# Linear attention with column-tiled products and a dense running state, and two reorderings at the start of the dense layer

## The edit

In attention, the k-v product of a chunk, four products of 128 by 128 (a pair of heads with itself and with each other), becomes eight products of 64 by 64, one for each head, whose outputs lie in the upper or the lower half of the partitions. The product of scores and v is split over the 128 steps of the output in two halves of 64. The sum of state and k-v product holds only the heads' own blocks, so it has half the columns; VectorE multiplies it by the decay of a chunk into a new tile `carry`, and ScalarE copies that in two instructions (one for each half of the partitions) to the tile that TensorE reads. TensorE makes the scores-times-v product of a chunk before the state product. Behind attention, where no extra tile is used, the rows of group 0 are loaded once tile 6's first layer is done and turned ahead of tile 7's second layer, and the copies of unit (1,0) wait for the second half of unit 1 of group 0 and no longer for unit 2.

```diff
-        state_sum = sb("state_sum", [P, PAIRS, 2, D])
+        state_sum = sb("state_sum", [P, PAIRS, D])
+        carry = sb("carry", [P, PAIRS, D])
...
+        def half(g):
+            return slice(g * SLOT, (g + 1) * SLOT)
+
+        def sums(ap):
+            return ap[:, 0:PAIRS * SLOT].rearrange("p (q d) -> p q d", q=PAIRS)[:, :, 0:D]
...
                 if c == 0:
-                    nc.vector.tensor_copy(state_sum[:], slots(ps_kv)).then_inc(sum_ready, 1)
+                    nc.vector.tensor_copy(state_sum[:], sums(ps_kv)).then_inc(sum_ready, 1)
                 else:
-                    nc.vector.tensor_tensor(state_sum[:], slots(ps_kv), state[:, c % 2, :, :, 0:D], ALU.add).then_inc(sum_ready, 1)
+                    dve.wait_ge(carry_ready, carried(b, c - 1))
+                    nc.vector.tensor_tensor(state_sum[:], sums(ps_kv), carry[:], ALU.add).then_inc(sum_ready, 1)
+                dve.wait_ge(sum_ready, carried(b, c))
+                nc.vector.tensor_tensor(carry[:], state_sum[:], w_pow[:, POW - 1, :].unsqueeze(2).to_broadcast([P, PAIRS, D]),
+                                        ALU.mult).then_inc(carry_ready, 1)
...
             def next_state(b, c):
-                act.wait_ge(sum_ready, carried(b, c))
-                act.wait_ge(state_read, carried(b, c - 2))
-                for q in range(PAIRS):
-                    for g in range(2):
-                        depth = slice(g * SLOT, (g + 1) * SLOT)
-                        ins = nc.scalar.activation(state[depth, (c + 1) % 2, q, g, 0:D], state_sum[depth, q, g, :], ACT.Copy,
-                                                   scale=w_pow[depth, POW - 1, q:q + 1])
+                act.wait_ge(carry_ready, carried(b, c))
+                act.wait_ge(y_done, done(b * NC + c - 1))
+                for g in range(2):
+                    ins = nc.scalar.activation(state[half(g), (c + 1) % 2, :, g, 0:D], carry[half(g)], ACT.Copy)
                 ins.then_inc(state_ready, 1)
...
                 for q in range(PAIRS):
-                    cols = slice(q * P, (q + 1) * P)
-                    mm = nc.tensor.matmul(ps_kv[:, cols], k_dec[:, c % 2, q, :, :].rearrange("p g d -> p (g d)"),
-                                          v_in[:, n, cols], start=True, stop=True)
+                    for g in range(2):
+                        h = 2 * q + g
+                        mm = nc.tensor.matmul(ps_kv[half(g), q * SLOT:(q + 1) * SLOT], k_dec[:, c % 2, q, g, :],
+                                              v_in[:, n, h * SLOT:(h + 1) * SLOT], start=True, stop=True)
...
             def from_chunk(b, c):
...
-                        mm = nc.tensor.matmul(ps_y[:, cols], att[:, c % 2, g, q * P:(q + 1) * P], v_in[:, n, cols],
-                                              start=(c == 0 and g == 0 and q == 0), stop=(g == 1 and q == PAIRS - 1),
-                                              skip_group_check=True)
+                        for t in range(2):
+                            mm = nc.tensor.matmul(ps_y[half(t), cols], att[:, c % 2, g, q * P + t * SLOT:q * P + (t + 1) * SLOT],
+                                                  v_in[:, n, cols], start=(g == 0 and q == 0),
+                                                  stop=(c == 0 and g == 1 and q == PAIRS - 1), skip_group_check=True)
+                if c == 0:
+                    mm.then_inc(y_done, 1)
...
                         chunk_kv(b, c)
                     elif not last:
                         scores(b + 1, 0)
+                    from_chunk(b, c)
...
                         from_state(b, c)
                     elif not first:
                         turn_x(b - 1, NC - 1)
-                    from_chunk(b, c)
...
-                sp.wait_ge(h_done[NHB - 1], n_used + 2)
-                sp.sem_inc(sp_go, 1)
+                sp.wait_ge(h_done[NHB - 1], now(E - 2))
                 load_rows(0)
...
                 def copies(g, q, parts=range(UF)):
-                    if isinstance(g, int) and g == 0:
+                    if isinstance(g, int) and g == 1 and q == 0:
+                        act.wait_ge(g_ready, half_g(1, 1))
+                    elif isinstance(g, int) and g == 0:
...
-                down(E - 1, 0)
...
-                turn_rows(0)
+                with pe.If(n_used > E):
+                    for h in range(2):
+                        down(E - 1, h)
...
+                    turn_rows(0)
                 with pe.If(n_used < E + 1):
-                    down(E - 1, 1)
+                    for j in range(KT):
+                        pe.wait_ge(h_split[j], now(E - 1))
+                    turn_rows(0)
+                    for h in range(2):
+                        down(E - 1, h)
```

More of the change, by code:

```diff
@@ L282, in build @@
         sum_ready = tile_sem("sum_ready")
+        carry_ready = tile_sem("carry_ready")
         state_ready = tile_sem("state_ready")
-        state_read = tile_sem("state_read")
         y_done = tile_sem("y_done")
@@ L1123, in from_chunk, with from_state @@
                         cols = slice(h * SLOT, (h + 1) * SLOT)
-                        mm = nc.tensor.matmul(ps_y[:, cols], att[:, c % 2, g, q * P:(q + 1) * P], v_in[:, n, cols],
-                                              start=(c == 0 and g == 0 and q == 0), stop=(g == 1 and q == PAIRS - 1),
-                                              skip_group_check=True)
+                        for t in range(2):
[4 more added lines that the diff above has]
+                    mm.then_inc(y_done, 1)
+            def from_state(b, c):
+                pe.wait_ge(state_ready, carried(b, c - 1))
+                for q in range(PAIRS):
+                    cols = slice(q * P, (q + 1) * P)
+                    mm = nc.tensor.matmul(ps_y[:, cols], rT[:, c % 3, cols],
+                                          state[:, c % 2, q].rearrange("p g d -> p (g d)"),
+                                          start=False, stop=(q == PAIRS - 1), skip_group_check=True)
                 mm.then_inc(y_done, 1)
@@ L1342, in _ @@
                                 x_tile(sp, t, par, row)
+                    sp.wait_ge(h_done[NHB - 1], n_used + 2)
+                    sp.sem_inc(sp_go, 1)
                 def load_rows(g):
@@ L1554, in _ @@
                 inverse(0, 3)
-                with act.Fori(1, NG - 1) as g:
+                for q in range(NQ):
+                    one_unit(1, q, False)
+                with act.Fori(2, NG - 1) as g:
                     for q in range(NQ):
@@ L1633, in _ @@
                 rows_of(E - 1)
[L1634 to L1646, removed]
                 def rows_low(g):
@@ L1761, in one_unit @@
                         finish(g, q - 1) if q else finish(g - 1, NQ - 1)
-                rows_low(0)
-                next_ids(0)
+                with dve.If(n_used > E):
+                    for h in range(2):
+                        weigh(E - 1, h)
+                    with dve.Fori(E, E + MORE, 2) as t0:
+                        for par in range(2):
+                            t = t0 + par
+                            with dve.If(t < n_used):
+                                x_low(t)
+                                w1_to_low(dve, t, par)
+                                low_halves(t)
+                                rows_of(t)
+                                for h in range(2):
+                                    weigh(t, h)
+                    rows_low(0)
+                    next_ids(0)
                 with dve.If(n_used < E + 1):
-                    weigh(E - 1, 1)
+                    rows_low(0)
+                    next_ids(0)
+                    for h in range(2):
+                        weigh(E - 1, h)
                 cap(0, 0)
@@ L1885, in _ @@
                 up(E - 1, 1)
-                down(E - 1, 0)
-                with pe.If(n_used > E):
-                    down(E - 1, 1)
[L1889 to L1896, removed]
                 def turn_rows(g):
@@ L1979, in one_group @@
                             second(g - 1, q + NQ - 2)
-                turn_rows(0)
-                with pe.If(n_used < E + 1):
-                    down(E - 1, 1)
+                with pe.If(n_used > E):
+                    for h in range(2):
+                        down(E - 1, h)
+                    with pe.Fori(E, E + MORE, 2) as t0:
+                        for par in range(2):
+                            t = t0 + par
+                            with pe.If(t < n_used):
+                                turn_tile(t, par)
+                                up(t, par)
+                                for h in range(2):
+                                    down(t, h)
+                    turn_rows(0)
+                with pe.If(n_used < E + 1):
+                    for j in range(KT):
+                        pe.wait_ge(h_split[j], now(E - 1))
+                    turn_rows(0)
+                    for h in range(2):
+                        down(E - 1, h)
                 pe.wait_ge(both_split, PIECES)
```

## The computation

```python
# 1. attention: 4 sequences, 8 heads, 768 steps, head size 48
for t in range(S):
    cur = einsum('bhd,bhe->bhde', u * k_t, v_t)
    y[:, :, t] = einsum('bhd,bhde->bhe', r_t, state + cur)
    state = w[..., None] * state + einsum('bhd,bhe->bhde', k_t, v_t)
# 2. routed layer: 3072 rows of 384, 8 experts, width 1024
do = x @ w_skip > 0
e_idx, gate_w = argmax(x[do] @ w_gate), softmax(...)[e_idx]
x[do] += gate_w * (relu(x[do] @ w1[e]) @ w2[e])        # e = e_idx of each row
# 3. dense layer, width 2048
h = x @ w_in
g = h * tanh(log1p(exp(h)))
out = g @ w_out
```

## The kernel as it stood

| | |
|---|---|
| time, median of three runs | 735.36 us (733.36 to 737.96) |
| profiled execution | 737.69 us, its span 735.9 us |
| TensorE busy | 691.5 us (94% of the span), mean granted clock 0.981 |
| VectorE, ScalarE, GpSimd busy | 515.8, 476.4, 186.0 us |
| chain that ended last | PE 82%, DVE 6%, issue 4%, ACT 3% |
| stretch 40 to 60 us (attention), busy of 20 us | PE 20.00, DVE 16.09, ACT 15.73, POOL 11.43 |
| stretch 120 to 140 us (attention) | PE 20.00, DVE 17.02, ACT 17.16, POOL 14.66 |
| stretch 160 to 180 us (rows to experts) | PE 8.40, DVE 15.76, ACT 3.93 |
| stretch 300 to 320 us (tile 7, group 0) | PE 16.49, DVE 10.97, ACT 4.21 |
| stretch 360 to 380 us (group 0) | PE 17.52, DVE 18.70, ACT 16.99 |

### Its profile

The page is one execution under the profiler, slowest core; times in us unless marked ns, Lnnn a source line. Parts: engine busy times, 40 slices in busy tenths (PEclk is TensorE's granted clock), DMA queues, the critical chain, the costliest instruction groups (busy, mean ns, idle before and its releaser), DMA issues.

```text
span 735.9 us, 11952 instructions
## 1 busy us (share of the span) xinstructions
PE 691.5 (94%) x4424; PEld 643.8 (87%) x4424; DVE 515.8 (70%) x605; ACT 476.4 (65%) x776; POOL 186.0 (25%) x173
## 2 busy tenths in 40 slices
PE   4999999946999999899989999999999999999994
PEld 4999989946999999788879999999999999999994
DVE  6778797848666666727786777767667777777682
ACT  2779787951666556346885776666676667766652
POOL 6546687740233223600000300020030003000202
PEclk9999999977999999999999999999999999999997
DMA  9877978426588876210010110011000101000101
GB/s 300 262 261 291 338 252 308 138 103 216 187 280 282 275 259 227 73 50 1 0 44 1 43 32 12 0 43 43 0 32 11 43 0 43 0 1 1 43 1 43
DMA packets 36817, 83.45 MB, mean 113 GB/s; under 512 B 4074, under 2 KB 19580, under 8 KB 36770
## 3 DMA queue, kind: packets, MB, share of 16 engines
q1 hardware_dynamic: 31728, 70.85, 28.3%
q0 software_dynamic: 4096, 11.77, 4.2%
q10 hardware_dynamic: 946, 0.21, 0.3%
HBM read 67.89 MB, written 15.79 MB: 114 GB/s over the span
## 4 chain that ended last, share of the span: by engine, by line
PE 82%; DVE 6%; issue 4%; ACT 3%; POOL 2%; DMA 2%; POOLq 0%; DVEq 0%; SPq 0%; ACTq 0%
PE ps_h L1913 8%; PE ps_h L1915 8%; PE ps_h L1914 8%; PE ps_y L1124 4%; PE ps_out L1931 4%; PE ps_out L1930 4%; PE ps_out L1929 4%; PE ps_att L1088 3%; PE ps_out L1860 3%; PE ps_out L1862 3%; PE ps_out L1861 3%; PE ps_kv L1100 2%; PE ps_h L1847 2%; PE ps_h L1846 2%; PE ps_h L1845 2%
## 5 line engine op out<-in xcount | busy, mean ns | idle before, releaser
L1402 POOL DMA_INDIRECT out_rows<-res,ids x24 | 35.0, 1458 | 377.4 <-ACT res L1493 332.8
L1913 PE MATMUL ps_h<-x_hi,both_hi 128*128 128x512 f32 x288 | 112.6, 391 | 0.0
L1915 PE MATMUL ps_h<-x_hi,both_lo 128*128 128x512 f32 x288 | 112.4, 390 | 0.0
L1914 PE MATMUL ps_h<-x_lo,both_hi 128*128 128x512 f32 x288 | 112.0, 389 | 0.0
L1516 ACT ACTIVATE h<-ps_h 128x512 f32<-128x512 f32 x92 | 53.7, 599 | 71.0 <-PE ps_h L1915 70.0
L1744 DVE SCALAR_TENSOR_TENSOR n<-e 128x2048 f32<-128x2048 f32 x24 | 55.0, 2292 | 40.2 <-ACT e L1520 40.2
L1740 DVE TENSOR_SCALAR e<-h 128x2048 f32<-128x2048 f32 x23 | 28.2, 1228 | 65.9 <-ACT h L1516 65.9
L1520 ACT ACTIVATE e<-e 128x2048 f32<-128x2048 f32 x24 | 46.0, 1916 | 29.3 <-DVE e L1740 29.3
L1915 PEld LDWEIGHTS ps_h<-x_hi,both_lo 128*128 128x128 f32 x288 | 54.0, 188 | 11.8
L1914 PEld LDWEIGHTS ps_h<-x_lo,both_hi 128*128 128x128 f32 x288 | 54.1, 188 | 10.5
L1913 PEld LDWEIGHTS ps_h<-x_hi,both_hi 128*128 128x128 f32 x288 | 54.1, 188 | 10.4
(11 more groups left out here) (265 smaller groups left out, 1894.8 us busy)
## 6 DMA issues: line engine op xcount, KB each, us to landing
turned_in<-in_turned_rk SPq DMA_DIRECT2D x24, 512.0 KB, 5.1
w_raw<-in_moe_w SPq DMA_DIRECT2D x8, 1536.0 KB, 8.9
w_in<-in_moe_w SPq DMA_DIRECT2D x8, 1536.0 KB, 6.8
rk_in<-in_rows_rk SPq DMA_DIRECT2D x24, 384.0 KB, 4.7
v_in<-in_rows_v SPq DMA_DIRECT2D x24, 256.0 KB, 5.7
both_raw<-in_w_pieces SPq DMA_DIRECT2D x8, 768.0 KB, 4.9
x<-sorted_rows SPq DMA_DIRECT2D x6, 772.0 KB, 4.4
sorted_rows<-y_tok SPq DMA_DIRECT2D x8, 386.0 KB, 5.8
```

Of the source, the lines that this page charges most:

```text
L1913: nc.tensor.matmul(ps_h2[f][:], win_hi[:, j, cols], x2_hi[:, j, :], start=(j == 0), stop=False)
L1914: nc.tensor.matmul(ps_h2[f][:], win_hi[:, j, cols], x2_lo[:, j, :], start=False, stop=False)
L1915: mm = nc.tensor.matmul(ps_h2[f][:], win_lo[:, j, cols], x2_hi[:, j, :], start=False, stop=(j == KT - 1))
```

## A guess before measuring

TensorE was taken to pace attention before the change and VectorE after it. From 735.4 us, 9 us for attention and 2 us for tile 7, group 0 and unit (1,0) gave 724.4; predicted 724.5 us, range 717 to 732.

## Measured

The kernel now needs 0.52% more time.

| | before | after |
|---|---|---|
| median of 20 runs | 734.82 us (729.94 to 740.01) | 738.37 us (734.33 to 741.74) |
| ratio, 95% interval | | 1.0052 (1.0033 to 1.0071) |
| profiled execution, its span | 737.69 us, 735.9 us | 735.88 us, 734.1 us |

The change makes the kernel 0.5% slower, 3.6 us by the medians; 724.5 us was forecast. The profiled execution of after is 2.5 us faster than its median and that of before 2.9 us slower than its own. So the two spans stand in the wrong order, and the traces serve for causes while the ratios serve for sizes.

The account below looks back on a forecast made before the run.

Parts of the forecast that it names:

- The saving on TensorE: In attention, column halves overlap like the scores' row halves, about 68 ns a pair, taking 1.15 us from a chunk's TensorE work.
- VectorE becomes the pace, at 5.45 us a chunk: In attention, VectorE replaces TensorE as the pace; a chunk gains 0.4 us on 23 chunks, 9 us.
- The state recurrence adds no wait: In attention, the chunk product moves ahead of the state product, so the state recurrence has time; no wait added.
- Group 0's rows turned ahead of tile 7's second layer, 2 us gained: Behind attention, covers part of the 2.3 us ahead of the first wide layer; 2 us together with unit (1,0)'s copies.
- Unit (1,0)'s earlier copies: In group 0, they shorten the 2.0 us wait for g_lo; 2 us together with turning group 0's rows earlier.
- The way to the other side: In attention, column halves run one after another, k-v product unchanged: 10 us more, 743 us; slower by over 1% had chance 0.05.

## Review

### Why the prediction was wrong

The cause of the measured outcome, first. The forecast gain came from attention, and it did not come: TensorE worked 26.7 us less there, and the pace stayed at 5.8 us a chunk, because VectorE and GpSimd, whose work on a chunk reaches TensorE as the decayed k and r, were together almost as slow as that already and became slower when pushed together; how far late rows hold them up is open. What made the kernel slower than before is small and lies in two places: with the change to attention alone it took 1.0026 of before (1.0005 to 1.0047), with the reorderings around expert tile 7 and group 0 alone 1.0023 (1.0003 to 1.0042), with both 1.0052 (1.0033 to 1.0071). At tile 7 the cause is seen: two short idle times of TensorE became one of 3.4 us, and its clock was at half behind it. In attention the cause of the last quarter of a per cent is open.

**The saving on TensorE: right.** The prediction took the 68 ns of a score product on half of the array for the products on halves of its columns and expected 1.15 us less a chunk. TensorE worked 26.7 us less in attention, 1.1 us a chunk: the scores-times-v product went from 1.73 to 0.96 us and the k-v product from 1.09 to 0.69, where 0.55 was expected. The Trainium skill, page "TensorE: Matmul & The Clock Gate", section "Part 3: Packing small matmuls — row/col tiling", treats products on distinct column groups as concurrent; the trace agrees.

**VectorE becomes the pace, at 5.45 us a chunk: the step that failed.** The prediction let a chunk fall from 5.86 to 5.45 us, 9 us in all. It stayed at 5.8: from the first masking of scores to the last, 23 chunks later, took 132.9 us before and 132.6 us after. VectorE's work was summed from its durations before, with 0.65 us for the new sum and carry, and room for waits was guessed. The sum and the carry (the sum times the decay of a chunk) took 0.85 us. The other durations did not hold: VectorE's decay of r took 830 ns on average before and 1064 ns after, with the same shape. Single ones took between 662 and 1494 ns (666 to 1369 before), and the median stayed at about 685, so more of them were long. In all VectorE worked 10.8 us more, about 0.45 us a chunk, where 0.1 was expected. And GpSimd, which had been busy for 14.66 of 20 us in one stretch of attention before, had no term in the sum at all. In the timeline of after:

```profile
90.63 1.01 POOL L611 TENSOR_TENSOR rku<-rk,u_b 128x384 f32<-128x384 f32 x1
90.70 1.48 DVE L705 TENSOR_TENSOR rT<-turned_in,r_pow 128x512 f32<-128x512 f32 x1
...
91.59 1.44 POOL L618 TENSOR_TENSOR k_dec<-rk_in,k_pow_rows 128x384 f32<-128x384 f32 x1
92.11 1.48 DVE L709 TENSOR_TENSOR kT<-turned_in,k_pow 128x512 f32<-128x512 f32 x1
...
93.64 1.16 PE L1096 MATMUL ps_att<-rT,kT 64*128 64x128 f32 x16 [1.58 <-DVE kT L709]
...
102.05 0.68 DVE L705 TENSOR_TENSOR rT<-turned_in,r_pow 128x512 f32<-128x512 f32 x1
102.65 0.68 DVE L709 TENSOR_TENSOR kT<-turned_in,k_pow 128x512 f32<-128x512 f32 x1
```

Beside products of GpSimd these two decays take 1.48 us each, and rT with GpSimd's products out of the way takes 0.68 us. VectorE's masking of the scores, a product of the same size with one input in PSUM, took 0.64 us each also where it ran beside GpSimd's `rk`. The Trainium skill, page "SBUF — State Buffer", section "SBUF: two separate sides", says that a VectorE instruction with two SBUF inputs and a GpSimd instruction that reads SBUF lock a shared port against each other for the whole instruction; the trace agrees in that GpSimd's k_dec went from 0.99 to 1.44 us there too. TensorE has to wait for kT (the decayed k) before it can make scores, and it did so 16 times, 14.8 us in all; for GpSimd's k_dec it waited 5.9 us.

Three runs bear on the size. With the multiply of the carry moved from VectorE to ScalarE the changed kernel took 4.3 us less. With one of GpSimd's three products a chunk left out, the changed kernel took 7.6 us less, and the kernel before 2.7 us less; these runs do not tell how much of it is VectorE's collisions and how much GpSimd's own row of work. And with nothing changed but the scores-times-v product, in column halves, the kernel took 0.9986 of before (0.9963 to 1.0009): TensorE worked 12.1 us less in attention, and about 1 us, within the noise, came of it, while VectorE's unchanged decay of k grew from 912 to 1104 ns. So attention was already close to the pace of VectorE and GpSimd together, and VectorE's busy share of 80% did not mean room of 20%.

**The state recurrence adds no wait: not isolated.** The prediction moved the scores-times-v product ahead of the state product and expected no wait from it. No run undid the new order of the two products. In four places TensorE waited ahead of the scores-times-v product, 5.1 us in all. In one of them, from 95.41 to 98.16 us, VectorE was busy choosing experts, and the output rows of the chunk before, which the product has to wait for, came only at 97.51 us.

**Group 0's rows turned ahead of tile 7's second layer, 2 us gained: wrong in sign.** Before the change the second layer began as soon as the first of tile 7's hidden rows were split, and waited 1.2 us later for the others. The transposes wait for all of them, as they write the same PSUM banks. The last ones are split behind a subtraction of VectorE that takes 4.5 us beside GpSimd's and 1.75 us without. So TensorE idled for 3.4 us, from 299.45 to 302.87 us. That is no more than before, where 1.2 us within the second layer and 2.3 us ahead of the transposes make 3.5; the 2.3 us that the prediction wanted to cover were gone and others stood in their place. The loss is in the clock: in one piece the idle time was followed by a granted clock of 0.50 (1.2 GHz) in the stretches from 302 to 308 us, in two pieces by the full clock throughout. The transposes took 2.79 us against 1.50 before. From the end of tile 7's first layer to the first wide matmul took 315.13 - 299.45 = 15.7 us in the changed kernel and 315.34 - 301.82 = 13.5 us before, 2.2 us more; 5.1 us of work at half clock, from 302.87 to 308, are an estimated 2.6 us of loss by themselves. With GpSimd's subtractions held back, TensorE idled for 2.3 us, the clock stayed full and it took 12.0 us: that is the gain the step was meant to bring, and it hung on when another engine ran. The whole kernel's time does not show it: the ratio went from 1.0023 to 1.0001, with overlapping intervals. The Trainium skill, page "TensorE: Matmul & The Clock Gate", section "Why this matters for your kernels", warns of idle gaps between bursts of matmuls. In the changed kernel the fall after the 3.4 us gap agrees with it.

**Unit (1,0)'s earlier copies: no effect seen.** They were to shorten a wait of TensorE for low parts of the dense layer (g_lo). TensorE's wait for g_lo in group 0 was 2.0 us before and after.

**The way to the other side.** The prediction's slower case was column halves that run one after another; they did not. The prediction gave no price to the way by which the gain was lost, the collisions of VectorE and GpSimd, nor to TensorE's clock behind an idle time.

What stays open. No run changed when the rows of attention arrive. GpSimd waited for them 28.3 us in attention after the change and 32.4 us before, and 37.6 us when one of its products was left out of the changed kernel; the DMA engines' busy share from 14 to 60 us was 0.92 after and 0.80 before. So late rows are a rival that was not tested, and may be what holds attention once GpSimd is faster. Why attention alone is slower and not merely unchanged is not settled either, and the traces do not show that it is: its last gate product began at 155.83 us before, at 153.08 in the changed kernel and at 155.39 with the change to attention alone. Stretches at 1.2 GHz in attention were seen in the traces of all four kernels with the new attention and not in that of before, but the kernel before with the product of GpSimd left out had one as well, from about 15 to 25 us, as had the one with only the scores-times-v product in halves (146 to 150 us), and no run took them away by themselves.

### What to carry to other kernels

When one engine is shortened, sum up the work of every other engine on the same chunk, those that wait a lot too, and take durations as they are under collision, not their means from the slower kernel: here a VectorE product with two inputs in SBUF took twice as long beside one of GpSimd. A wait for all parts of a tile costs more than a wait for the first, so before work is moved ahead of a pipeline that starts on the first part, look at what produces the last part and who runs beside it. Idle time in one piece can cost more than the same idle time in two: 3.4 us at once were followed by 5 us at half clock, 1.2 and 2.3 us by none.

### What the runs showed of the hardware

- A VectorE multiply of 128x512 with two SBUF inputs took 0.68 us alone and 1.48 us beside a GpSimd multiply; a subtraction of 128x1536 took 1.75 us alone and 4.5 us beside one. A multiply of 128x512 with one input in PSUM took 1.29 us for two in a row beside a GpSimd multiply (31.23 us in the changed kernel) and 1.27 us without one (97.98 us).
- After 3.4 us without a matmul the granted clock of TensorE was 0.50 for the first 5 us of work in the changed kernel. With GpSimd's subtractions held back there were 2.28 us without a matmul at the same place and the clock stayed full.
- A low share of work was no sure sign of a drop: in attention one followed a stretch of 2 us with 0.74 us of work (50 to 52 us in the changed kernel), while in the kernel before the clock stayed at 1.00 through a stretch of 2 us with 0.19 us of work (308 to 310 us).
- Attention, unchanged between them, ended 4.6 us apart in two profiled executions: the last gate product began at 157.50 us in the trace of the reorderings alone and at 152.94 us in that with GpSimd held back. One trace of this kernel does not measure a gain of that size.
